# A fold whose first feature tile starts with one unsplit fp32 product, and whose second tile is split in thirds

### What is the reference?

```python
state = gamma * state + k[t] outer v[t]      # per batch and head, 768 steps, 4 x 8 heads of 64
y[t] = scale * q[t] @ state
x = y as (3072 tokens, 512)
h = (x @ w1) * (x @ w2) @ w3                 # (512,1024), (512,1024), (1024,1024)
x2 = h @ w_out                               # (1024,512)
out = maximum(maximum(x2 @ m1, x2 @ m2), x2 @ m3) @ m_out   # (512,768) x3, (768,512)
```

### What was edited?

Three things change in the fold. First, the product of the first feature tile for bank 0 is one fp32 matmul of the raw columns as they land, in place of three fp32r products; the high and low parts of the raw columns 512 to 640 of this tile are no longer made, and its first part is split over 512 columns in place of 640. Second, the second feature tile is split on ScalarE and VectorE in the three column parts of 640, 384 and 512, with TensorE waiting for each part where it first needs it; the tiles after it are split in one piece as before. Third, TensorE does six products of zeros in front in place of ten. A new semaphore tells the load that reuses the first raw buffer that the fp32 product has read it. The part of the diff that is left out creates semaphores for the later stages only where they are used.

```diff
--- before.py
+++ after.py
@@ -32,6 +32,18 @@
 FOLD_COLS = D + FF1
 
 FIRST_ROWS = (slice(0, HEAD), slice(HEAD, HEAD + 3 * P), slice(HEAD + 3 * P, FOLD_COLS))
+
+
+def fold_parts(k):
+
+    if k == 0:
+        return (slice(0, D),) + FIRST_ROWS[1:]
+    return FIRST_ROWS if k == 1 else (slice(0, FOLD_COLS),)
+
+
+def fold_parts_to(k):
+
+    return sum(len(fold_parts(i)) for i in range(k + 1))
 
 
 
@@ -257,6 +269,7 @@
         Y, DSTATE = (4, 5), 6
 
         fold_loaded = [sem(f"fold_loaded{i}") for i in range(3)]
+        raw_used = sem("raw_used")
         head_loaded, next_loaded, table_loaded = sem("head_loaded"), sem("next_loaded"), sem("table_loaded")
         k_loaded = [sem(f"k_loaded{i}") for i in range(2)]
         q_loaded = [sem(f"q_loaded{i}") for i in range(3)]
...
@@ -378,7 +392,7 @@
 
         MO_STEPS = {4: (0, 1), 5: (2, 3), 6: (4, 5, 6)}
 
-        WARM = 10
+        WARM = 6
 
         X_STORES = (3, 3, 2, 2, 2)
 
@@ -450,7 +464,9 @@
                         sp.dma_start(fold_raw[0][:, part], fold[0, :, part]).then_inc(loaded, 16)
                     return
                 if k >= 3:
-                    sp.wait_ge(fold_split, k)
+                    sp.wait_ge(fold_split, fold_parts_to(k - 3))
+                    if k == 3:
+                        sp.wait_ge(raw_used, 1)
                 sp.dma_start(fold_raw[k % 3][:, :], fold[k]).then_inc(fold_loaded[k % 3], 16)
 
             def load_w12(p):
@@ -848,11 +864,15 @@
             for j in range(K1):
                 for i in range(K1):
                     if j == 0 and i == 0:
-                        pe.wait_ge(fold_split, 1)
-                    elif j == 0 and i in (1, 4):
-                        pe.wait_ge(fold_split, 2 if i == 1 else 3)
+
+                        pe.wait_ge(head_loaded, 16)
+                        nc.tensor.matmul(bank[0][:, :], fold_raw[0][:, D:HEAD], fold_raw[0][:, 0:D], start=True,
+                                         stop=False, skip_group_check=True).then_inc(raw_used, 1)
+                        continue
+                    if j < 2 and i in (0, 1, 4):
+                        pe.wait_ge(fold_split, fold_parts_to(j - 1) + (0, 1, 4).index(i) + 1)
                     elif i == 0:
-                        pe.wait_ge(fold_split, j + 3)
+                        pe.wait_ge(fold_split, fold_parts_to(j))
                     if j < K1 - 1:
                         mm = fold_step(j, i)
                     elif i < K1 - 2:
@@ -1148,14 +1168,15 @@
 
             def fold_high(k):
                 if k == 0:
-                    for part, loaded in zip(FIRST_ROWS, (head_loaded, next_loaded, fold_loaded[0])):
+                    for part, loaded in zip(fold_parts(0), (head_loaded, next_loaded, fold_loaded[0])):
                         act.wait_ge(loaded, 16)
                         copy(fold_hi[0][:, part], fold_raw[0][:, part]).then_inc(fold_hi_done, 1)
                     return
                 act.wait_ge(fold_loaded[k % 3], 16 * (k // 3 + 1))
                 if k >= 2:
                     act.wait_ge(fold_used, k - 1)
-                copy(fold_hi[k % 2][:, :], fold_raw[k % 3][:, :]).then_inc(fold_hi_done, 1)
+                for part in fold_parts(k):
+                    copy(fold_hi[k % 2][:, part], fold_raw[k % 3][:, part]).then_inc(fold_hi_done, 1)
 
             fold_high(0)
             fold_high(1)
@@ -1450,14 +1471,10 @@
                       piece_hi[p][:, n]).then_inc(piece_split, 1)
 
             def fold_low(k):
-                if k == 0:
-                    for i, part in enumerate(FIRST_ROWS):
-                        dve.wait_ge(fold_hi_done, i + 1)
-                        minus(fold_lo[0][:, part], fold_raw[0][:, part], fold_hi[0][:, part])\
-                            .then_inc(fold_split, 1)
-                    return
-                dve.wait_ge(fold_hi_done, k + 3)
-                minus(fold_lo[k % 2][:, :], fold_raw[k % 3][:, :], fold_hi[k % 2][:, :]).then_inc(fold_split, 1)
+                for i, part in enumerate(fold_parts(k)):
+                    dve.wait_ge(fold_hi_done, fold_parts_to(k - 1) + i + 1)
+                    minus(fold_lo[k % 2][:, part], fold_raw[k % 3][:, part], fold_hi[k % 2][:, part])\
+                        .then_inc(fold_split, 1)
 
             nc.vector.memset(zeros[:, :], 0.0).then_inc(zeroed, 1)
             fold_low(0)
```

More of the change, by code:

```diff
@@ L291, in up @@
                stores, temps, v_temp, join, done=None):
+            both, inner = [sem(f"{x}{tag}") for x in ("product", "s1_done", "t_done", "v_done", "c11_copied",
+                                                      "c21_done", "c22_done", "c12_done")], [None] * 5
+            if slots_hi:
+                inner = [sem(f"{x}{tag}") for x in ("items_hi", "items_ready", "t_made", "c11_joined", "joined")]
             return Up(weights, groups, first_piece, banks, slots_hi, slots_lo, raw, t2, t3, t4, results, places,
                       stores, temps, v_temp, join, done or products_done(BATCH * weights * groups),
[L294 to L297, removed]
+                      *inner[:3], *both[:5], inner[3], *both[5:], inner[4],
                       [sem(f"stored{tag}_{i}") for i in range(len(results))])
```

### Where does the old version spend its time?

The page is one execution under the profiler, slowest core; times in us unless marked ns, Lnnn a source line. Parts: engine busy times, 40 slices in busy tenths (PEclk is TensorE's granted clock), DMA queues, the critical chain, the costliest instruction groups (busy, mean ns, idle before and its releaser), DMA issues.

```text
span 829.3 us, 15029 instructions
## 1 busy us (share of the span) xinstructions
PE 820.8 (99%) x5904; PEld 805.0 (97%) x5904; DVE 603.2 (73%) x1048; ACT 282.5 (34%) x546; POOL 200.9 (24%) x186
## 2 busy tenths in 40 slices
PE   9999999999999999999999999999999999999998
PEld 7889989999999999999999999999999999999998
DVE  4868676885666677888878778875775686897664
ACT  4556561230130222345555422310220120344541
POOL 0035431132231423223220115211211215211000
PEclk9999999999999999999999999999999999999999
DMA  8849993224224246378798232141131122369772
GB/s 334 337 177 362 357 335 125 79 96 181 88 99 157 96 144 233 126 278 320 249 354 290 83 126 89 67 143 68 67 143 66 68 105 88 123 214 338 227 254 102
DMA packets 77143, 149.10 MB, mean 180 GB/s; under 512 B 4752, under 2 KB 54288, under 8 KB 76048
## 3 DMA queue, kind: packets, MB, share of 16 engines
q1 hardware_dynamic: 77072, 148.14, 49.7%
HBM read 91.76 MB, written 56.36 MB: 179 GB/s over the span
## 4 chain that ended last, share of the span: by engine, by line
PE 94%; DMA 2%; DVE 2%; issue 1%; ACT 0%; SPq 0%; POOL 0%; DVEq 0%; POOLq 0%; ACTq 0%
PE bank L834 29%; PE bank L835 29%; PE bank L836 29%; PE bank L875 2%; PE bank L927 2%; DMA kt_sb<-qkv 1%; PE bank L961 1%; PE bank L891 1%; DMA fold_raw<-fold 1%; DVE m_lo L1415 1%; DVE xs_lo L1415 0%; DVE fold_lo L1415 0%; ACT kt_sb L1181 0%; DVE temp L1534 0%; PE bank L910 0%
## 5 line engine op out<-in xcount | busy, mean ns | idle before, releaser
L751 POOL TENSOR_TENSOR h_set<-h_set 128x384 f32<-128x384 f32 x100 | 109.8, 1098 | 349.5 <-DVE h_set L1586 162.8
L834 PE MATMUL bank<-xs_hi,m_hi 128*128 128x384 f32 x504 | 168.9, 335 | 1.3 <-DVE v_temp L1534 0.6
L835 PE MATMUL bank<-xs_lo,m_hi 128*128 128x384 f32 x504 | 168.4, 334 | 0.0
L836 PE MATMUL bank<-xs_hi,m_lo 128*128 128x384 f32 x504 | 168.4, 334 | 0.0
L834 PE MATMUL bank<-xs_hi,w_hi 128*128 128x384 f32 x448 | 150.0, 335 | 0.0
L836 PE MATMUL bank<-xs_hi,w_lo 128*128 128x384 f32 x448 | 149.6, 334 | 0.0
L835 PE MATMUL bank<-xs_lo,w_hi 128*128 128x384 f32 x448 | 149.6, 334 | 0.0
L1534 DVE TENSOR_TENSOR h_set<-h_set,bank 128x384 f32<-128x384 f32 x140 | 77.5, 554 | 63.0 <-PE bank L836 58.3
L1534 DVE TENSOR_TENSOR temp<-temp,bank 128x384 f32<-128x384 f32 x152 | 83.0, 552 | 52.1 <-PE bank L836 51.9
L1135 ACT ACTIVATE h_set<-bank 128x384 f32<-128x384 f32 x56 | 27.6, 493 | 236.8 <-PE bank L836 236.8
L834 PEld LDWEIGHTS bank<-xs_hi,m_hi 128*128 128x128 f32 x504 | 94.6, 188 | 2.7 <-DVE v_temp L1534 1.5
(11 more groups left out here) (110 smaller groups left out, 1373.8 us busy)
## 6 DMA issues: line engine op xcount, KB each, us to landing
h_raw<-h_scratch SPq DMA_DIRECT2D x98, 384.0 KB, 5.6
h_scratch<-h_set SPq DMA_DIRECT2D x28, 768.0 KB, 3.4
h_scratch<-h_set SPq DMA_DIRECT2D x28, 576.0 KB, 2.9
k_sb<-qkv SPq DMA_DIRECT2D x12, 512.0 KB, 5.5
q_sb<-qkv SPq DMA_DIRECT2D x12, 512.0 KB, 6.5
v_sb<-qkv SPq DMA_DIRECT2D x12, 512.0 KB, 5.6
x_scratch<-x_set SPq DMA_DIRECT2D x8, 768.0 KB, 4.4
x_raw<-x_scratch SPq DMA_DIRECT2D x4, 1536.0 KB, 6.7
```

The source lines that it names most:

```text
L751: return nc.gpsimd.tensor_tensor(dst, a, b, ALU.subtract)
L834: nc.tensor.matmul(dst, w_hi, v_hi, start=first, stop=False, skip_group_check=True)
L835: nc.tensor.matmul(dst, w_hi, v_lo, start=False, stop=False, skip_group_check=True)
L836: return nc.tensor.matmul(dst, w_lo, v_hi, start=False, stop=last, skip_group_check=True)
```

### How fast was the old version?

| what | value |
|---|---|
| time before, median of 3 runs | 830.93 us (828.94 to 832.88) |
| the profiled execution's own time | 831.05 us |
| its span in the profile | 829.3 us |
| TensorE products busy | 820.8 us (99%) |
| VectorE busy | 603.2 us (73%) |
| ScalarE busy | 282.5 us (34%) |
| GpSimd busy | 200.9 us (24%) |
| share of TensorE in the chain that ended last | 94% |

### What was expected?

TensorE was taken to bound the kernel, busy nearly without a break; the earlier start counted for nothing and the closed break for 1.0 us, so 830.9 minus 1.0 gave 829.9 us, range 828.0 to 831.9.

### Did it help?

About level: a run takes 0.18% less time than it did.

| | before | after |
|---|---|---|
| median, runs taken side by side | 829.91 us (22 runs, 827.51 to 832.99) | 828.65 us (22 runs, 827.09 to 831.51) |
| ratio | | 0.9982, 95% interval 0.9974 to 0.9991 |
| the profiled execution's own time | 831.05 us | 827.64 us |
| its span | 829.3 us | 825.8 us |

The change makes the kernel faster by 0.18%, 1.5 us by the ratio (0.7 to 2.2 us by its interval) and 1.3 us by the medians. The forecast was 1.0 us and 829.9 us. The three runs shown ahead of the prediction had a median of 830.93; over 22 runs the same kernel stands at 829.91, so the starting point itself was 1.0 us high.

A forecast was written before the change was run, and what follows sets the result against it.

The forecast's parts named there:

- the closed break: TensorE ahead of the second feature tile: splitting it in thirds has its first columns ready near 10.5, closing a 1.0 us break.
- comes by DMA and does not move: Last third of the first feature tile, needed by the fifth group: its arrival by DMA stays the same after the change.
- is lost again: First tile: TensorE reaches the next group some 0.5 us earlier, but waits at the fifth group, so the tile's end stays.
- 11.27: End of the first tile on TensorE: eleven products from 8.42 at 0.24 us each, the last ending near 11.27.
- TensorE waits for little behind the fold: After the head: the longest TensorE wait in the first 160 us is 0.8, so the saved microsecond reaches the end.
- The way to slower: First tile: a break before the fifth group keeps TensorE at half pace, ending near 15.6, for 834.2 us; slower, chance 0.02.
- The price of the unsplit product: Head, first bank: one unsplit product of 512 columns takes about 1.86 us, from 0.46 for 128 columns, ending at 5.7.

### Why was the prediction right in direction and size, and where a step of it missed?

The prediction said 829.9 us, 1.0 us less than before, because a break of 1.0 us on TensorE at the head would close. Measured were 828.65 against 829.91 us over 22 runs each, ratio 0.9982 (0.9974 to 0.9991), so 1.5 us less (0.7 to 2.2).

**The main cause is that TensorE no longer waits for the split of the whole second feature tile. It starts on that tile at 10.54 and 10.53 us in the two profiles of the changed kernel, against 12.26 and 12.48 in the two of the kernel before.** The second tile's products need its landing, its split, and the end of the first tile's products. Split in one piece, the tile is ready 3.3 us behind its landing; in three parts its first 640 columns are ready 1.6 us behind it. With the split in three parts alone put into the kernel before, the end of the first tile becomes the limit (second tile at 11.03 in the trace), and the kernel took 828.91 against 830.24 us, ratio 0.9991 (0.9982 to 1.0). With the unsplit product and six zeros alone the first tile ended early, but TensorE then waited for the whole split, and the kernel took 830.05 against 830.24, ratio 1.0001 (0.9992 to 1.0009). With both, on the same chip, it took 828.98 against 830.24, ratio 0.9978 (0.9967 to 0.9989). So the earlier start gains nothing measurable without the parts. That it adds to them is seen in the traces (10.53 against 11.03) and not in the times: the medians are alike, 828.98 and 828.91, and the intervals of the ratios overlap. The forecast of the closed break holds: the wait of TensorE for the low part of the second tile, 0.8 us before, is gone from the list.

**The step that missed: the last third of the first tile "comes by DMA and does not move", so the earlier start "is lost again".** The products of a tile come in eight groups, one for each bank of PSUM, and the fifth group is the first that needs the last third. The prediction saw that the unsplit product lets TensorE come earlier, and wrote this off because the one trace it had showed the third landing at 7.01 us:

```profile
7.01 0.63 ACT L1135 ACTIVATE fold_hi<-fold_raw 128x512 fp32r<-128x512 f32 x1 [2.26 <-DMA fold_raw<-fold]
```

That is the latest of eight profiles. The third is split 1.36 us behind its landing and the changed kernel needs it at 7.8, so a landing up to 6.4 is early enough. In the two profiles of the changed kernel it landed at 5.77 and 5.22; TensorE did not wait there, and ended the first tile at 10.5, where the prediction had 11.27. Whether the third moved by luck or by the change is open. In the three profiles with six zeros it landed at 5.18 to 5.77, in the five with ten or forty at 5.97 to 7.01, and the second tile landed at 7.60 to 8.02 against 8.57 to 9.14, without an overlap. Against a lasting shift speaks that the kernel with the unsplit product and six zeros alone, whose second tile started at 10.93 in its profile, gained no time.

**The size.** An estimate from these rows, which takes all eight landings as draws for either kernel (the second tile's were 7.6 to 9.1, mean 8.53): for each of them, the second tile of the kernel before starts at the landing plus 3.34, but not before the end of the first tile at 11.0 to 11.3; that of the changed kernel at the latest of 10.53, the third's landing plus 4.09 (split 1.36, twelve products from 7.81 to 10.54), and its own landing plus 1.6. The means are 11.9 and 10.7, so 1.2 us. With the parts alone it would start at 11.0 to 11.3, so 0.6 to 0.9 of this is the parts, and 0.3 to 0.6 the earlier start on top. If the landings belong to the kernels instead, the two profiles of each give 12.4 and 10.5, so 1.8 us. The measured 1.5 (0.7 to 2.2) fits both. The forecast's 1.0 is the worth of the parts alone with the late landing of one trace, and leaves the advance out. By the first reckoning it is near in part by luck: the closed break was put too high, and the advance at nothing.

**That it reaches the end.** The prediction held that TensorE waits for little behind the fold. With forty zeros in front in place of ten the second tile started at 16.98, 5.1 us behind the 11.9 of that average, and the kernel took 5.7 us more (4.5 to 7.1): no take-up is seen. A delay does not test whether an advance meets loads that come too late; for that there are the lists of TensorE's waits in both profiles of the changed kernel, which name no transfer. The profiled spans, 829.3 and 825.8, differ by 3.5 us: 1.7 us lie at the head, part of them through the landings (8.92 against 7.85), and 1.9 us come in the attention and in front of the second block, where both kernels do the same. Of these, 0.8 is a stretch between 340 and 480 us in which TensorE of the kernel before stood idle; the second profile of the changed kernel has one of 0.6 there, so it is not the change. Where the rest comes from stays open.

**The rivals.** The way to slower that the prediction named, TensorE kept at half its pace through the first tile by a break ahead of the fifth group, did not come: the break was not there, and the products were 0.23 us apart from 5.96 on. In the second profile a wait of 0.52 us ahead of the second group left them 0.23 apart all the same. The six zeros are no side matter: with ten in front of the unsplit product it ran from 5.5 to about 7.1 and the second tile started at 11.91 instead of 10.5. The zeros end at 3.98 with six, just past the landing of the first columns at 3.67, and that is why the product can take the time in which TensorE used to multiply zeros. Six zeros in front of the three split products were not run.

**The price of the unsplit product.** It was put at 1.86 us, four times the 0.46 of a 128-column product of zeros. In the first profile of the change the next product starts 1.77 us behind it (3.78 and 5.55). This is no clean measure: VectorE's low part for that next product was ready only at 5.49, and in the other two profiles with six zeros, too, the next product starts 0.05 to 0.06 behind the low part. So the price there was at most 1.77, and it was less in the others, where the two records of the product end 1.34 and 1.25 us behind its start. The Trainium skill, in "FP8 and Floating Point Precision", section TensorE Precision Notes, says that a true fp32 product makes four passes through the array. The trace agrees: in the run with forty zeros an unsplit product of 128 columns takes 0.23 us at the quick pace (38 records, two to a product, start between 5.8 and 10.0 us), as long as a split product of 512 columns. So the unsplit product costs TensorE more than the three split ones that it replaces (an estimate from 0.23 a pass at the quick pace: 0.9 against 0.7 us), and pays only because it can start before the split.

### What carries over to other kernels?

Where a unit of work needs the last of several inputs, list them all with their times (data, split, the end of the work ahead): bringing one forward pays only down to the next, and can be worth nothing until another has moved. A landing read from one profile is one draw, and it may move with the change itself; before an advance is written off because data come late, compare the margin with the landings in several profiles of both kernels. In these traces warming products past the landing of the first real operand delayed the work behind them once that work no longer waited for a split (10.53 against 11.91).

### What did the runs show of the hardware that was not expected?

The same loads, issued at the same time to within 0.01 us, landed at quite different times. A landing is read here as the start of ScalarE's copy that waited for it; the rate is what all DMA moved between 4 and 6 us.

| kernel | zeros | last third of the first tile lands | second tile lands | DMA rate | second tile starts on TensorE |
|---|---|---|---|---|---|
| before | 10 | 7.01 | 8.92 | 198 GB/s | 12.26 |
| before, second profile | 10 | 6.69 | 9.14 | 176 | 12.48 |
| before, with the second tile in thirds | 10 | 6.74 | 9.07 | 176 | 11.03 |
| the change with ten zeros | 10 | 6.36 | 8.57 | 174 | 11.91 |
| before with forty zeros | 40 | 5.97 | 9.09 | 192 | 16.98 |
| the change | 6 | 5.77 | 7.85 | 311 | 10.54 |
| the change, second profile | 6 | 5.22 | 8.02 | 289 | 10.53 |
| the change without the thirds | 6 | 5.18 | 7.60 | 355 | 10.93 |

In all three profiles with six zeros the DMA engines moved 289 to 355 GB/s in these two microseconds, in the five others 174 to 198. Why is open; the unsplit product alone does not do it, as the change with ten zeros is among the slow ones.

The moment at which TensorE's pace doubles moved as well. The granted clock reads 1.00 in every window of the first 7 us, but the distances tell two paces. The first six zeros take 0.45 us each (1.05 to 3.78); in the run with forty they are at half of that, 0.23 us, from 4.3 us on. In the trace of before the weight loads of the second and third split product start 0.43 us apart (5.49 and 5.92), which is the 1.2 GHz level, and from 6.23 on the products stand 0.23 apart, which is the 2.4 GHz level. Of the unsplit product in three profiles of the kernels with six zeros:

| kernel | unsplit product, two records | next product | its low part ready |
|---|---|---|---|
| the change, first profile | 3.78, for 1.99 us | 5.55, no wait in PE's row | 5.49 |
| the change, second profile | 3.78, for 1.34 us | 5.63, after a wait of 0.52 | 5.58 |
| the change without the thirds | 3.80, for 1.25 us | 5.66, after a wait of 0.61 | 5.60 |

With the same work ahead of it the product took a third less in two of them, so the pace rose while it ran. The Trainium skill, in "TensorE: Matmul & The Clock Gate", Part 1, has the slow level as the default that activity releases, at a point that varies from run to run; these rows agree. It costs nothing here: in all three the next product starts right behind VectorE's low part, and in both profiles of the change the second tile starts at 10.53 to 10.54.
